# Attention and two expert layers on one core: probability transposes two steps behind the scores, ranks in spare columns of a score bank

**Trace summary.** How to read it: one execution, slowest core, us unless ns; L and a number is a source line. 1 busy time by engine, 2 the same in 40 slices (tenths; PEclk the granted TensorE clock), 3 DMA queues, 4 the chain that set the end, 5 groups by cost and what they waited for, 6 DMA issues and landing times. The chain is left out here.

```text
span 1101.0 us, 23960 instructions
## 1 busy us (share of the span) xinstructions
PE 986.9 (90%) x5844; PEld 800.3 (73%) x5845; DVE 510.3 (46%) x1797; ACT 473.6 (43%) x1140; POOL 228.8 (21%) x315
## 2 busy tenths in 40 slices
PE   6888788788749999999999999948999999999996
PEld 3666666666547888888888888837888888888884
DVE  3766767766765363365444663364411123111132
ACT  4655655656625253255353552423422234222242
POOL 2222232222441111111112111111121112211121
PEclk7898999989969999999999999969999999999998
DMA  4222222225227251152424551016511115111110
GB/s 171 69 89 90 97 87 82 102 77 194 66 109 286 90 188 39 39 183 87 144 64 163 185 185 39 20 50 219 215 49 39 48 41 187 49 39 48 39 39 2
DMA packets 45125, 110.37 MB, mean 100 GB/s; under 512 B 5932, under 2 KB 6812, under 8 KB 45088
## 3 DMA queue, kind: packets, MB, share of 16 engines
q1 hardware_dynamic: 36064, 86.91, 23.4%
q0 software_dynamic: 8880, 22.43, 5.7%
q10 hardware_dynamic: 144, 0.60, 0.2%
HBM read 86.32 MB, written 25.46 MB: 102 GB/s over the span
## 5 line engine op out<-in xcount | busy, mean ns | idle before, releaser
L928 PE MATMUL h_ps<-slots,xhi 128*128 (+1 forms) x440 | 180.8, 411 | 5.3 <-DVE xlo L1080 4.8
L928 PE MATMUL y_ps<-slots,hThi 128*128 x440 | 181.6, 413 | 3.9 <-DVE hTlo L1136 3.9
L930 PE MATMUL y_ps<-slots,hTlo 128*128 x440 | 174.5, 397 | 0.0
L929 PE MATMUL y_ps<-slots,hThi 128*128 x440 | 174.4, 396 | 0.0
L929 PE MATMUL h_ps<-slots,xhi 128*128 (+1 forms) x440 | 173.6, 395 | 0.0
L930 PE MATMUL h_ps<-slots,xlo 128*128 (+1 forms) x440 | 173.4, 394 | 0.0
L1136 DVE TENSOR_TENSOR hTlo<-hT_ps,hThi 128x512 fp32r<-128x512 f32 x110 | 70.8, 685 | 181.6 <-ACT hThi L1059 181.6
L1080 DVE TENSOR_TENSOR xlo<-x_ps,xhi 128x512 fp32r<-128x512 f32 x57 | 39.3, 690 | 239.4 <-ACT xhi L1034 239.1
L1028 ACT ACTIVATE hid<-h_ps 128x512 f32<-128x512 f32 x110 | 65.8, 599 | 191.5 <-PE h_ps L930 191.5
L1054 ACT ACTIVATE yrow<-y_ps,paybuf 128x512 f32<-128x512 f32 x55 | 37.8, 687 | 217.4 <-PE y_ps L930 217.2
L786 DVE TENSOR_TENSOR slots<-staging,slots 128x1024 f32 x88 | 105.3, 1257 | 6.4 <-ACT slots L780 3.8
(11 more groups left out here) (178 smaller groups left out, 1492.9 us busy)
## 6 DMA issues: line engine op xcount, KB each, us to landing
staging<-in_w SPq DMA_DIRECT2D x48, 1024.0 KB, 6.4
xin<-bucket SPq DMA_DIRECT2D x57, 256.0 KB, 2.7
raw<-in_qk SPq DMA_DIRECT2D x24, 520.0 KB, 3.5
values<-in_v SPq DMA_DIRECT2D x24, 256.0 KB, 3.6
bucket<-zeros POOLq DMA_DIRECT2D x10, 264.0 KB, 2.3
bucket<-zeros SPq DMA_DIRECT2D x6, 264.0 KB, 2.1
paybuf<-bucket POOLq DMA_DIRECT2D x55, 8.0 KB, 2.1
consts<-in_consts ACTq DMA_DIRECT2D x1, 584.0 KB, 5.7
```

What stands on the lines that cost most here:

```text
L928: pe.matmul(out, lhs_hi[:, c, :], hi, start=(start and k == 0), stop=False, skip_group_check=True)
L929: pe.matmul(out, lhs_hi[:, c, :], lo, start=False, stop=False, skip_group_check=True)
L930: mm = pe.matmul(out, lhs_lo[:, c, :], hi, start=False, stop=(stop and k == len(chunks) - 1), skip_group_check=True)
```

**Starting point.**

| | before |
|---|---|
| time, median of 3 runs | 1099.51 us |
| the profiled execution: time, span | 1102.56 us, 1101.0 us |
| TensorE matmul busy, share of the span | 986.9 us, 90% |
| VectorE busy | 510.3 us, 46% |
| ScalarE busy | 473.6 us, 43% |
| GpSimd busy | 228.8 us, 21% |
| mean granted TensorE clock (share of full speed) | 0.948 |

**Reference program.**

```python
scores = scale * np.matmul(q, k.transpose(0, 1, 3, 2))
keep = is_sink | in_window              # 4 sink keys, a window of 128
scores = np.where(keep, scores, -1e9)
a = np.exp(scores - scores.max(-1, keepdims=True))
a = a / (a.sum(-1, keepdims=True) + 1e-9)
x = np.matmul(a, v)                     # rows of 512 = 8 heads x 64
# first expert layer: x -> logits = x @ w_gate -> idx = argmax(logits)
#   out[rows of e] = gate * (relu(x @ w1[e]) @ w2[e])
# second expert layer: the same with a bias per modality
```

**Change tried.** The turn of a pair and its copy to SBUF move from one step behind the scores to two. The products with the values move from odd to even steps, and stand four steps behind the scores' step instead of three. The copy of the tile's output (`oT`) and the turning back of the rows move one step later. The ranks go into spare columns of a score bank instead of the bank that holds the gate's logits; VectorE copies them to SBUF in a new first operation of its step (`keep_ranks`). `rank` moves ahead of the values' products and turns of its step.

```diff
+    ranks = sb("ranks", [P, 2 * E], F32)
...
-    sink_ps, logit_ps, rank_ps, total_ps = (m_ps[0:3 * H * NSINK, 0:P], m_ps[:, 256:256 + H * E], m_ps[:, 128:136],
-                                            m_ps[:, 136:144])
+    sink_ps, logit_ps, ranks_ps = (m_ps[0:3 * H * NSINK, 0:P], m_ps[:, 256:256 + H * E],
+                                   s_ps[1][:, 0, KEYS:KEYS + 2 * E])
...
         def gate(g, b):
             pe.wait_ge(oT_ready, b * NBLK + (g + 1))
-            if has(b, 4 * g - 1):
-                pe.wait_ge(pos_ready, b * NBLK + g)
...
             pe.wait_ge(onehot_ready, b * NBLK + (g + 1))
-            if has(b, 4 * g + 7):
-                pe.wait_ge(sink_ready, b * NBLK + (g + 2))
-            pe.matmul(rank_ps, before, onehot[:, :], start=True, stop=True, skip_group_check=True)
-            pe.matmul(total_ps, ones, onehot[:, :], start=True, stop=True, skip_group_check=True)\
+            if not has(b, 4 * g + 9):
+                pe.wait_ge(probs_ready, B * STEPS)
+            pe.matmul(ranks_ps[:, 0:E], before, onehot[:, :], start=True, stop=True, skip_group_check=True)
+            pe.matmul(ranks_ps[:, E:2 * E], ones, onehot[:, :], start=True, stop=True, skip_group_check=True)\
               .then_inc(rank_ready, 1)
...
         def step(s, b):                      # TensorE
             if has(b, s):
                 scores(s, b)
-            if s % 2 == 1 and has(b, s - 2):
-                weigh(s - 3, b)
-            if has(b, s - 1):
-                turn(s - 1, b)
-            if s % 4 == 2 and has(b, s - 3):
-                turn_rows((s - 3) // 4, b)
-            if s % 4 == 3 and has(b, s - 4):
-                gate((s - 4) // 4, b)
             if s % 4 == 1 and has(b, s - 6):
                 rank((s - 6) // 4, b)
+            if s % 2 == 0 and has(b, s - 3):
+                weigh(s - 4, b)
+            if has(b, s - 2):
+                turn(s - 2, b)
+            if s % 4 == 3 and has(b, s - 4):
+                turn_rows((s - 4) // 4, b)
+                gate((s - 4) // 4, b)
...
         def step(s, b):                      # ScalarE
-            if has(b, s - 1):
-                out_T(s - 1, b)
+            if has(b, s - 2):
+                out_T(s - 2, b)
             if has(b, s):
                 exps(s, b)
-            if s % 4 == 1 and has(b, s - 2):
-                g = (s - 2) // 4
+            if s % 4 == 2 and has(b, s - 3):
+                g = (s - 3) // 4
...
+        def keep_ranks(g, b):                # VectorE
+            dve.wait_ge(rank_ready, b * NBLK + (g + 1))
+            nc.vector.tensor_copy(ranks[:, :], ranks_ps).then_inc(rank_kept, 1)
+
         def seat(g, b):
-            dve.wait_ge(rank_ready, b * NBLK + (g + 1))
+            dve.wait_ge(rank_kept, b * NBLK + (g + 1))
...
         def step(s, b):
+            if s % 4 == 1 and has(b, s - 6):
+                keep_ranks((s - 6) // 4, b)
             if has(b, s):
                 highest(s, b)
+            if s % 4 == 2 and has(b, s + 2):
+                split_q((s + 2) // 4, b)
+            if has(b, s - 2):
+                out_T(s - 2, b)
             if s % 4 == 3 and has(b, s - 4):
                 normalise((s - 4) // 4, b)
-            if s % 4 == 2 and has(b, s + 2):
-                split_q((s + 2) // 4, b)
-            if has(b, s - 1):
-                out_T(s - 1, b)
```

More of the change, by code:

```diff
@@ L200, in attention @@
     rank_ready = sem("rank_ready")
+    rank_kept = sem("rank_kept")
     pos_ready = sem("pos_ready")
@@ L589, in choose @@
                           cst("descend"), gmax_ready, onehot_ready)
+        def keep_ranks(g, b):
+            dve.wait_ge(rank_ready, b * NBLK + (g + 1))
+            nc.vector.tensor_copy(ranks[:, :], ranks_ps).then_inc(rank_kept, 1)
         def seat(g, b):
-            dve.wait_ge(rank_ready, b * NBLK + (g + 1))
+            dve.wait_ge(rank_kept, b * NBLK + (g + 1))
             dve.wait_ge(gsum_ready, b * NBLK + (g + 1))
             dve.wait_ge(x_ready, b * NBLK + (g + 1))
-            find_place(nc, dve, (place_own, b * 3 * NBLK + 3 * g), rank_ps, total_ps, carry, onehot, place, place1,
+            find_place(nc, dve, (place_own, b * 3 * NBLK + 3 * g), ranks[:, 0:E], ranks[:, E:2 * E], carry, onehot, place, place1,
                        gate_small, None, position[:, g % 2:g % 2 + 1], xrow[:, g % 2, D + 1:D + 2], pos_ready)
         def step(s, b):
+            if s % 4 == 1 and has(b, s - 6):
+                keep_ranks((s - 6) // 4, b)
             if has(b, s):
                 highest(s, b)
+            if s % 4 == 2 and has(b, s + 2):
+                split_q((s + 2) // 4, b)
+            if has(b, s - 2):
+                out_T(s - 2, b)
             if s % 4 == 3 and has(b, s - 4):
                 normalise((s - 4) // 4, b)
-            if s % 4 == 2 and has(b, s + 2):
-                split_q((s + 2) // 4, b)
-            if has(b, s - 1):
-                out_T(s - 1, b)
             if s % 4 == 0 and has(b, s - 5):
```

**Forecast.** The prediction took a chain across engines to bound the attention stage: 32 us of idle time gained less 12 us for rank waits, 20 us net, giving 1079 us, 8 times in 10 between 1058 and 1099.

**Effect.** Run time went down by 0.74%.

| | before | after |
|---|---|---|
| time, median of 20 runs each | 1099.67 us | 1090.63 us |
| ratio after/before, 95% interval | | 0.9926, 0.9907 to 0.9944 |
| profiled execution: time, span | 1102.56, 1101.0 us | 1089.28, 1087.7 us |
| TensorE busy, whole span | 986.9 us | 970.5 us |
| VectorE busy, whole span | 510.3 us | 526.8 us |

The change made the kernel 0.74% faster, 9.0 us by the medians where 20.7 us had been forecast (1079 us). The two profiled executions lie 13.3 us apart.

A forecast was written before the change was run, and what follows sets the result against it.

The forecast's parts named there:

- Two thirds of the idle time, 32 us: Attention stage, 20 to 275 us: turning two steps behind saves two thirds of TensorE's 47.4 us idle time, 32 us.
- waits for the exponentials: Attention stage: 30.6 us of TensorE's idle time are turns waiting for the exponentials of the step just before.
- The price of the ranks, 12 us: Ranks right after the scores: TensorE may stand up to about 1 us in each of 24 tiles; half of 24 us charged.
- the strongest way to the other side: Rank wait holds TensorE for the full choice, 24 x 1.66 = 40 us, ending near 1108 us; slower by over 1%: 0.10.
- a step older: Attention stage: with turns two steps behind, the copies that the values' products need are a step older; no separate size given.
- Carried through to the end: After the attention stage: the 20 us net gain reaches the kernel's end, because the expert stages only start sooner.

**Why the prediction was wrong.**

The direction was right; the gain and its cause were not. 20.7 us were forecast, 9.0 us measured. The 1090.63 us lie inside the forecast range (1058 to 1099), but the saving that the forecast rests on did not come, and the gain came from a term that it did not have: that the direction came out right is luck.

- **"Two thirds of the idle time, 32 us" is the step that failed.** The prediction let two thirds of TensorE's 47.4 us of idle time go with the deeper pipeline. Over the same 1842 TensorE instructions (tiles 2 to 23 of the stage's 24) the idle time was 47.47 us before and 48.12 us after: nothing was saved. The waits for the exponentials did go, as the prediction said, but three others of the same total came: 19.7 us for the copy of the tile's output, 15.6 us for the choice of the expert, 12.8 us for VectorE's copy. They lie on one chain that goes through TensorE, VectorE and ScalarE once per tile: moving ScalarE's copy of the output ahead of the exponentials, and nothing else, cut the idle time to 32.56 us. At full clock a tile takes 11.12 us on that chain, against 11.35 us before.
- **The main cause of the measured gain is TensorE's granted clock.** The same instructions were busy 186.81 us instead of 202.52, with the clock at 0.98 instead of 0.91: before it fell in about every second tile, after in two tiles only. That the clock alone is worth so much is shown on the kernel before: with its order kept and zeros multiplied in its gaps, the clock was 1.00, that stretch fell from 249.99 to 234.02 us, level with the changed kernel's 234.93, and the whole kernel took 1087.99 us, 12.1 us less. The prediction had no term for the clock, though the profile before showed 0.89 from 20 to 275 us. The Trainium skill, "TensorE: Matmul & The Clock Gate" (Part 1), has it that "the default state is throttled, and activity releases the throttle"; the kernel with filled gaps agrees, by 12.1 us.
- **The price of the ranks, 12 us, was nearly right.** TensorE's wait for the choice of the expert measured 15.6 us in tiles 2 to 23, 0.49 us in a full one; with the ranks one step later it went, and the kernel fell from 1090.63 to 1081.41 us. The 40 us of the strongest way to the other side (the full choice, 1.66 us, in each of 24 tiles) did not come near.
- **Two waits were missing from the sum.** The output copy now stands behind two exponentials on ScalarE while TensorE waits for it. With the copy ahead of them the wait went from 20.6 to 0.3 us and the kernel from 1090.63 to 1079.66 us. And TensorE waits 12.8 us for VectorE's copy ahead of the values' products, a copy that the prediction took to be in time because it is a step older.
- **"Carried through to the end" did not hold.** Of the 15.1 us gained in tiles 2 to 23, 1.8 us were lost again by the first product of the expert stage. At the end of the attention stage GpSimd's subtractions for the first expert's weights held VectorE (a copy of 0.17 us took 7.69 us): leaving them out shortened the way from the 23rd tile's sinks to the first expert product by 12.2 us after and by 7.6 us before, so by this measure, one execution of each kernel, they took 4.6 us of the gain. The Trainium skill, "SBUF — State Buffer" (Who interferes with whom), says that a copy on VectorE can contend with GpSimd for a shared pair of ports, and that the one that does not get it is fully blocked; the copy of 7.69 us, 0.17 us without the subtractions, agrees.

In the profiled pair the account closes: up to the second tile's sinks +1.8 us (they are turned a step later), tiles 2 to 23 -15.1 us, from there to the first expert product +1.8 us, the rest -1.9 us, together -13.3 us. The medians lie 9.0 us apart, because the profiled execution of before was 2.9 us above its median and that of after 1.4 us below.

Three things stay open. Where the loop over the batches starts again, VectorE stands idle for 2.95 us in the changed kernel; the tile there and the one behind it, where the clock fell, took 13.26 and 12.31 us, and at the next start 12.88 and 12.91 us, against 11.32 and 11.80, 11.35 and 11.80 us before. That is 5.1 us, and what makes VectorE stand was not tried. Why the new order is granted the higher clock elsewhere, with as much idle time, is not shown. And four of the 20 runs of the kernel before took 1090.40 to 1093.27 us, as little as the changed kernel, the other 16 took 1098.30 us and more; their clocks were not recorded, so whether those four kept the higher clock is not known.

**What to carry to other kernels.**

Before crediting a wait with the time it shows, follow the chain past it: when a wait goes, ask which instruction of the next engine in line then comes last, and compare idle time over equal work, not over equal time. Read the granted clock of the stretch as a term of the sum of its own: here it was worth more than the reordering. And look at what runs beside the pipeline's drain, since work started earlier can meet other neighbours there.

**What the hardware showed that was not expected.**

- Multiplying zeros in gaps of 0.75 and 1.15 us, once each per tile, raised the granted clock of the stretch from 0.91 to 1.00 and made the kernel 12.1 us faster.
- The sum of the idle time does not tell the clock: with the output copy ahead of the exponentials TensorE was idle for 32.56 of 231.36 us at a clock of 0.91, in the changed kernel for 48.12 of 234.93 us at 0.98. In both the clock fell only at the starts of batches, after stands of 0.87 to 2.81 us, and was 1.00 in the full tiles between. In the kernel before it fell in one tile and stayed at 1.00 in the next, with like waits in each (1.15 to 1.21 us and 0.75 to 0.76 us). What decides was not found out.
- A VectorE copy stayed held for 7.69 us, across three GpSimd subtractions and a small copy in a row, and not only for one of them; it began 0.5 us before the first subtraction, while GpSimd issued a scatter.
- The changed kernel's 20 runs go from 1086.82 us at a mean clock of 0.965 to 1094.99 us at 0.950.
